# Loads begun one after the other: the order and the waits of the SyncE queue in a one-core RWKV, gMLP and channel-mix kernel

## The chip, the core and the metric

The kernel runs on one core of a Trainium2 chip. It is one launch: a program for five engines that meet at semaphores. TensorE multiplies and transposes, VectorE (DVE in the rows) and ScalarE (ACT) do the elementwise work and read TensorE's results out of PSUM, GpSimd (POOL) does small products, and SyncE (SP) issues the DMAs. The metric is the device time in microseconds. Before the change, three runs gave 374.21, 377.70 and 377.75 us, median 377.7 us.

## The reference

Three parts follow each other, all in float32.

```
attention:  B=2, H=8, S=768, D=48; for t in range(S):
    y[t]  = r[t] . (state + (u*k[t]) outer v[t])
    state = w[t][:, None] * state + k[t] outer v[t]
gMLP:       h = gelu(x @ w_in)            (384 -> 1024, tanh form), u, v = halves of h
            v = (v - mean)/sqrt(var+1e-6) * g_ln;  v = w_sg @ v + b_sg   (768 x 768 over time)
            x = x + (u * v) @ w_out
channel mix: xk, xr = mixes of x and x shifted by one step (mu_k, mu_r)
            out = sigmoid(xr @ w_r) * (relu(xk @ w_k)**2 @ w_v)
```

Here x is y with the heads side by side: 768 steps by 384 channels for each of two batches.

## The kernel before

**Pairs and slots.** The recurrence over time is written as matmuls. The 16 (batch, head) combinations are taken as 8 pairs, q = 0 to 7. The 768 steps are 12 chunks of 64. Inside a chunk the products of r and k under the decays w are built in six levels (blocks of 1, 2, 4, up to 32 steps), which needs k and r scaled by products of w before each level. Across chunks a scan carries the 48 x 48 states. The work is laid out in 22 slots. Pair q does level l in slot 2q + l, so three pairs are in work at once, and each pair needs in order: its k, r and w turned (transposed) by TensorE and copied out by ScalarE, the six levels, `kt` (k turned back, line 1206), `u` (k times v, line 1224), the scan, `yl` (line 1235) and `y` (line 1248), and last a copy of y into `yT` (ScalarE, line 732), which SyncE stores into the half `xT` of its batch.

Slots 0 to 5 are the filling. From slot 6 on the pattern repeats every two slots: an even slot holds, on TensorE, level 4, `kt`, level 2, turn w, level 0, turn k, `u`; an odd slot holds level 5, level 3, turn r, `yl`, level 1, a turn of one row block of w_sg (line 1211) and `y`. Row blocks 0 to 3 of w_sg are turned in slots 7, 9, 11 and 13, block 4 in slot 14 between its level 2 and its level 0, block 5 in slot 15. From slot 16 on the first matmuls of the gMLP stand between the levels. After slot 21 TensorE runs the dense matmuls of both batches (lines 1287 to 1289).

**Fixed orders.** Each engine runs a list written out by hand. Nothing is decided at run time: an engine that waits at a semaphore holds up all that stands behind it on its own list.

**What is loaded.** For a pair, r, k and w come as three DMAs of 288 KB into one of three sets of buffers `raw` (line 505), and ScalarE lays them out for the turns (`tok`, line 824). v comes as four DMAs of 72 KB (line 516), with rows of 192 bytes. w_sg comes in six row blocks of 384 KB into a ring of three buffers (line 528), so block t + 3 waits until block t is turned. w_in comes in three row blocks of 512 KB (line 531). ScalarE rounds each w_in block to its high half (line 836) and VectorE subtracts to get the low half (line 982), in the slots that the tables `HIGH_SLOTS` and `LOW_SLOTS` give; in slot 13 the cast of w_in's third block stands on ScalarE ahead of the copy of w_sg's turned block 3 (line 698) and of the copy of y of pair 3 into `yT`.

**The queue of SyncE.** It issues all these DMAs in one list and waits only where a buffer has to be free or data has to be ready. It never waits for a load to land, so up to the three-buffer limit loads pile up behind each other.

Of the kernel before, what the change touches and what calls it, by code (L numbers as in the profile page):

```python
# [12 lines left out]
P = 128  # L13
# [3 lines left out]
def rwkv_gmlp_channel_mix_kernel(nc, r, k, v, w, u, w_in, g_ln, w_sg, b_sg, w_out,  # L17
# [15 lines left out]
    NP = B * H // 2  # L33
# [82 lines left out]
    def row_at(x, q):  # L116
        return ROW_JOBS.index(("row", q, x)) + 1
# [5 lines left out]
    RING = 3  # L123
    A_ZEROED, VT_ZEROED = (7, 8, 9, 10), 1
    TOKS, RAWS, LONG = 2, 3, 1
# [19 lines left out]
    def join_at(q, l):  # L145
        return JOINS.index((q, l)) + 1

    HIGH_SLOTS = {("inv", 0): 4, ("inv", 1): 5, ("inv", 2): 13, ("inu", 0): 14, ("inu", 1): 15, ("inu", 2): 16,
                  ("sg", 0): 8, ("sg", 1): 10, ("sg", 2): 12, ("sg", 3): 15, ("sg", 4): 16, ("sg", 5): 17,
                  ("out", 0): 21, ("out", 1): 21, ("out", 2): 21}  # L150
    LOW_SLOTS = {("inv", 0): 4, ("inv", 1): 5, ("inv", 2): 14, ("inu", 0): 16, ("inu", 1): 17, ("inu", 2): 17,
                 ("sg", 0): 18, ("sg", 1): 18, ("sg", 2): 19, ("sg", 3): 20, ("sg", 4): 20, ("sg", 5): 21,
                 ("out", 0): 21, ("out", 1): 21, ("out", 2): 21}
    HIGH_LIST = sorted(HIGH_SLOTS, key=HIGH_SLOTS.get)
    LOW_LIST = sorted(LOW_SLOTS, key=LOW_SLOTS.get)
    PIECES = len(HIGH_LIST)
# [4 lines left out]
    def segments(q):  # L161
        found = []
        for x in range(2):
            row = (2 * (q % PPB) + x) * D
            first = min(D, P - row % P)
            found.append((64 * x, row // P, row % P, first))
            if first < D:
                found.append((64 * x + first, row // P + 1, 0, D - first))
        return found
# [21 lines left out]
    with ExitStack() as ctx:  # L191
        def sem(name):
            return ctx.enter_context(nc.semaphore(name))

        def at(name, shape, dt, offset):
            return nc.alloc_sbuf_tensor_at(name, shape, dt, offset=offset)
# [77 lines left out]
        for s in (3, 2, 1, 0):  # L274
# [8 lines left out]
        raw = [{x: at(f"raw_{x}{s}", [P, 2 * C * D], F32, home + 8 * C * D * n) for n, x in enumerate("krw")}  # L283
               for s, home in enumerate((A0, A_sg, A_out))]
# [61 lines left out]
        raw_in = [{x: sem(f"raw_{x}_in{s}") for x in "krw"} for s in range(RAWS)]  # L346
        second_rows = sem("second_rows")
        rows_laid = sem("rows_laid")
        v_in = [sem(f"v_in{s}") for s in range(4)]
        sg_in = [sem(f"sg_in{t}") for t in range(C)]  # L350
        win_in = [sem(f"win_in{m}") for m in range(MT)]
# [78 lines left out]
        def flat(t):  # L430
            return t.ap().rearrange("p c x -> p (c x)")
# [61 lines left out]
        @block.sync  # L493
        def _(sp):
            def load_pair(q):

                b, p = q // PPB, q % PPB
                if q == RAWS + 1:
                    sp.wait_ge(second_rows, 3)
                elif q > RAWS:  # L500
                    sp.wait_ge(rows_laid, max(row_at(x, q - RAWS) for x in "krw"))
                for kind, src in (("w", w), ("k", k), ("r", r)) if q else (("k", k), ("r", r), ("w", w)):
                    to, landed = (raw[(q - 1) % RAWS][kind][:, :], raw_in[(q - 1) % RAWS][kind]) if q else (
                        flat(tok[0][kind])[:, 0:2 * C * D], tok_in[kind])
                    sp.dma_start(to.rearrange("p (x n) -> p x n", x=2),
                                 src[b, 2 * p:2 * p + 2].rearrange("x (p c) d -> p x (c d)", p=P)).then_inc(landed, 16)

            def load_v(q):
                b, p = q // PPB, q % PPB
                if q >= 4:  # L510
                    sp.wait_ge(mixed, q - 3)
                else:
                    sp.wait_ge(late_zeroed, VT_ZEROED + q)
                for x in range(2):
                    for g in range(2):
                        sp.dma_start(vt[q % 4][CHUNK[g], g, :, 64 * x:64 * x + D],
                                     v[b, 2 * p + x].rearrange("(c g p) d -> g p c d", g=2, p=CH)[g]
                                     ).then_inc(v_in[q % 4], 16)

            def store_y(q):  # L520
                sp.wait_ge(y_copied, q + 1)
                for src, m, dst, n in segments(q):
                    sp.dma_start(xT[q // PPB][dst:dst + n, m, :], yT[src:src + n, :]).then_inc(yt_stored, 16)

            def load_sg(t):
                if t >= RING:
                    sp.wait_ge(turned, turn_at[("sg", t - RING)] + 1)
                sp.dma_start(sgn[:, t % RING, :], w_sg[t * P:(t + 1) * P, :]).then_inc(sg_in[t], 16)

            def load_win(m):  # L530
                sp.dma_start(win_raw[:, m, :], w_in[m * P:(m + 1) * P, :]).then_inc(win_in[m], 16)

            def load_last_of_mlp():
                with nc.allow_non_contiguous_dma(reason="a few hundred words of parameters"):
                    sp.dma_start(gcol[:, :], g_ln.rearrange("(t p) -> p t", p=P)).then_inc(params_in, 16)
                    sp.dma_start(muk[:, :], mu_k.rearrange("(t p) -> p t", p=P)).then_inc(params_in, 16)
                    sp.dma_start(mur[:, :], mu_r.rearrange("(t p) -> p t", p=P)).then_inc(params_in, 16)
                sp.wait_ge(rows_laid, max(row_at(x, 2 * RAWS) for x in "krw"))
                sp.dma_start(wout_raw[:, :, :], w_out.rearrange("(m p) f -> p m f", p=P)).then_inc(wout_in, 16)

            load_pair(0)
            load_pair(1)
            load_pair(2)
            load_pair(3)
            load_win(0)
            load_v(0)
            load_win(1)
            load_pair(4)
            load_sg(0)
            load_v(1)  # L550
            load_pair(5)
            load_sg(1)
            load_win(2)
            load_v(2)
            load_pair(6)
            load_sg(2)
            load_v(3)
            load_pair(7)
            for q in range(NP):
                store_y(q)  # L560
                if q + 4 < NP:
                    load_v(q + 4)
                if q < RING:
                    load_sg(RING + q)
                if q == RING:
                    load_last_of_mlp()
            sp.wait_ge(turned, turn_at[("r", NP - 1)] + 1)
            sp.dma_start(bbc[:, :], b_sg.rearrange("(a s) -> a s", a=1).broadcast_to([P, S])).then_inc(bias_in, 16)

            sp.wait_ge(made, group_at[("U", 1, FT * 2 - 1)] + 1)  # L570
            for m in range(MT):
                sp.dma_start(wk_raw[:, m, :], w_k[m * P:(m + 1) * P, :]).then_inc(wk_in[m], 16)
            sp.wait_ge(made, group_at[("G", 1, FT * 2 - 1)] + 1)
            sp.dma_start(wr_raw[:, :, :], w_r.rearrange("(m p) f -> p m f", p=P)).then_inc(wr_in, 16)
            sp.wait_ge(g_made, 2 * FT * 2)
            sp.dma_start(wv_raw[:, :, :], w_v.rearrange("(m p) f -> p m f", p=P)).then_inc(wv_in, 16)
            for b in range(B):
                for j in range(C):
                    n = b * C + j
                    sp.wait_ge(o_made, n + 1)  # L580
                    sp.dma_start(out[b, j * P:(j + 1) * P, :], ot[n % 3][:, :]).then_inc(o_out[n % 3], 16)
            for x in range(3):
                sp.wait_ge(o_out[x], 16 * (2 * C // 3))
# [80 lines left out]
        def _(act):  # L664
# [162 lines left out]
            def high_half(piece):  # L827
                kind, n = piece
                _, source, hi = halves(piece)
                if kind == "sg":  # L830
                    if n == 0:
                        act.wait_ge(rows_laid, max(row_at(x, 2 + RAWS) for x in "krw"))
                    act.wait_ge(copied, turn_at[("sg", n)] + 1)
                else:
                    act.wait_ge(wout_in if kind == "out" else win_in[n], 16)
                nc.scalar.copy(hi, source).then_inc(w_high, 1)

            for slot in range(SLOTS):
                for job in act_jobs(slot):
# [10 lines left out]
                    elif job[0] == "high":  # L850
                        for piece in HIGH_LIST:
                            if HIGH_SLOTS[piece] == slot:
                                high_half(piece)
# [40 lines left out]
        def _(dve):  # L894
# [214 lines left out]
            for slot in range(SLOTS):  # L1109
# [19 lines left out]
                for piece in LOW_LIST:  # L1129
                    if LOW_SLOTS[piece] == slot:  # L1130
                        low_half(piece)
# [277 lines left out]
```

## Time and profile before

| what | value |
|---|---|
| median of three runs | 377.7 us (374.21 to 377.75) |
| the profiled execution | 378.42 us, its span 376.7 us |
| TensorE busy | 359.4 us (95%), 4909 matmuls and 4909 weight loads |
| VectorE, ScalarE, GpSimd busy | 236.2, 180.3, 73.8 us |
| chain that ended last | TensorE 89%, "issue" 4%, ScalarE 3%, VectorE 2%, DMA 1% |
| TensorE clock, mean | 0.98 of full |
| DMA | 23.73 MB, of it 11.64 MB in the first 60 us |

The profiled execution stands 0.7 us above the median. "Issue" is idle time that no recorded event ends. The time from 0 to about 153 us is the recurrence, with the first gMLP matmuls from 115 us on; from there to the end TensorE has dense matmuls only. In the timeline a row merges instructions of one line; in brackets stands the idle time of the engine before the row and what ended it. DMA issues are on SPq, and what a DMA needs from its issue to its landing is told apart from how long the issue takes.

### The profile page before, as it was taken

The page shows a single profiled execution, that of the slowest core. Times are in us where ns is not written, and L with a number is a line of the kernel's source. Part 1 is how long each engine was busy: PE and PEld are TensorE (multiplying, and loading weights), DVE is VectorE, ACT ScalarE, POOL GpSimd, SP SyncE. Part 2 cuts the span into 40 slices and gives each one's busy share as a digit, 9 for nine tenths or more (in the row PEclk, how much of TensorE's full clock was granted, in tenths as well). Part 3 has the DMA queues.
Part 4 walks back from the last instruction along what each step waited for, and adds up shares of the span by engine and source line. Part 5 has one row for each costly group of instructions (what it writes and reads, how often), then busy time and mean ns, then how long its engine had stood idle before and what let it go on. Part 6 is the DMA issues. An engine that isn't in the chain of part 4 may idle for free.

```text
span 376.7 us, 11220 instructions
## 1 busy us (share of the span) xinstructions
PE 359.4 (95%) x4909; PEld 334.9 (89%) x4909; DVE 236.2 (63%) x399; ACT 180.3 (48%) x310; POOL 73.8 (20%) x113
## 2 busy tenths in 40 slices
PE   8888898999988999999999999999999999999996
PEld 6766787888866889999899999999999999999996
DVE  5887578688886688675453679788953116752111
ACT  3755367577575457611240681388738003753000
POOL 6860102102000000000000026039600001851000
PEclk9998599999999999999999999999999999999999
DMA  7699704224340110200000040050000111000011
GB/s 237 221 266 274 187 3 108 53 60 111 66 117 6 34 25 11 75 2 0 0 2 0 2 167 3 14 217 2 0 2 0 44 42 42 2 0 2 21 58 48
DMA packets 27776, 23.73 MB, mean 63 GB/s; under 512 B 15696, under 2 KB 25296, under 8 KB 27728
## 3 DMA queue, kind: packets, MB, share of 16 engines
q1 hardware_dynamic: 27312, 23.02, 21.4%
q8 instruction: 39, 0.64, 0.7%
q14 instruction: 9, 0.07, 0.1%
q10 hardware_dynamic: 416, 0.00, 0.1%
HBM read 18.29 MB, written 2.36 MB: 55 GB/s over the span
## 4 chain that ended last, share of the span: by engine, by line
PE 89%; issue 4%; ACT 3%; DVE 2%; DMA 1%; ACTq 0%; POOL 0%; DVEq 0%; POOLq 0%
PE ps L1287 22%; PE ps L1289 21%; PE ps L1288 21%; PE ps L1277 9%; PE ps L1201 5%; PE ps L1224 3%; PE ps L1248 2%; PE ps L1206 2%; PE ps L1235 2%; DMA ucol<-in_u_dram 1%; PE ps L1211 1%; PE ps L1256 1%; ACT yT L732 1%; ACT tok_k L824 1%; ACT kU L684 0%
## 5 line engine op out<-in xcount | busy, mean ns | idle before, releaser
L660 POOL TENSOR_TENSOR sq_f<-sq_f 128x384 f32<-128x384 f32 x32 | 33.8, 1071 | 74.9 <-ACT sq_f L802 74.8
L1277 PEld LDWEIGHTS ps<-r,kT 48*64 48x64 f32 x1920 | 33.0, 137 | 11.8 <-issue 9.1
L1277 PE MATMUL ps<-r,kT 48*64 48x32 f32 x1920 | 37.4, 222 | 3.9 <-issue 3.7
L1096 DVE TENSOR_TENSOR ot<-ps,ee 128x384 f32<-128x384 f32 x12 | 6.7, 557 | 54.6 <-PE ps L1289 54.6
L1081 DVE TENSOR_TENSOR sq_l<-sq_f,sq_h 128x384 fp32r<-128x384 f32 x32 | 27.7, 864 | 10.4 <-ACT sq_h L807 10.4
L1288 PE MATMUL ps<-xk_l,wk_h 128*128 128x384 f32 x96 | 32.2, 335 | 0.0
L1289 PE MATMUL ps<-xk_h,wk_l 128*128 128x384 f32 x96 | 32.2, 335 | 0.0
L1287 PE MATMUL ps<-xk_h,wk_h 128*128 128x384 f32 x96 | 32.2, 335 | 0.0
L1289 PE MATMUL ps<-wv_h,sq_l 128*128 128x384 f32 x96 | 32.1, 334 | 0.0
L1287 PE MATMUL ps<-wv_h,sq_h 128*128 128x384 f32 x96 | 32.1, 334 | 0.0
L1288 PE MATMUL ps<-wv_l,sq_h 128*128 128x384 f32 x96 | 32.1, 334 | 0.0
L1288 PE MATMUL ps<-wsg_l,vn_h 128*128 128x384 f32 x96 | 32.1, 334 | 0.0
L1289 PE MATMUL ps<-wsg_h,vn_l 128*128 128x384 f32 x96 | 32.1, 334 | 0.0
L1287 PE MATMUL ps<-wsg_h,vn_h 128*128 128x384 f32 x96 | 32.1, 334 | 0.0
L929 DVE TENSOR_TENSOR kT<-kT,wb 112x384 f32<-112x384 f32 x40 | 22.4, 560 | 13.5 <-PE ps L1277 13.4
L955 DVE COPY_PREDICATED aT<-mask,ps 128x384 f32<-128x384 int8 x40 | 26.5, 663 | 0.0
L779 ACT CAST g_h<-uT 128x384 fp32r<-128x384 f32 x16 | 8.2, 514 | 32.9 <-DVE uT L1048 32.9
L936 DVE TENSOR_TENSOR r<-r,wb 112x384 f32<-112x384 f32 x40 | 22.2, 555 | 0.0
L655 POOL TENSOR_TENSOR wk_l<-wk_raw,wk_h 128x1024 fp32r<-128x1024 f32 x3 | 8.2, 2776 | 67.3 <-ACT wk_h L880 67.3
L807 ACT CAST sq_h<-sq_f 128x384 fp32r<-128x384 f32 x32 | 16.3, 509 | 6.6 <-POOL sq_f L660 6.3
L612 POOL TENSOR_TENSOR wb<-wb 112x192 f32<-112x192 f32 (+3 forms) x32 | 11.8, 378 | 37.8 <-DVE r L936 37.5
L1287 PEld LDWEIGHTS ps<-wv_h,sq_h 128*128 128x128 f32 x96 | 18.0, 188 | 0.0
(158 smaller groups left out, 905.9 us busy)
## 6 DMA issues: line engine op xcount, KB each, us to landing
vt<-in_v_dram SPq DMA_DIRECT2D x32, 72.0 KB, 4.3
sgn<-in_moe_w_sg_dram SPq DMA_DIRECT2D x6, 384.0 KB, 4.8
out_dram<-ot SPq DMA_DIRECT2D x12, 192.0 KB, 1.9
raw_w<-in_w_dram SPq DMA_DIRECT2D x7, 288.0 KB, 6.1
raw_k<-in_k_dram SPq DMA_DIRECT2D x7, 288.0 KB, 5.8
raw_r<-in_r_dram SPq DMA_DIRECT2D x7, 288.0 KB, 6.2
xT<-yT SPq DMA_DIRECT2D x12, 144.0 KB
win_raw<-in_moe_w_in_dram SPq DMA_DIRECT2D x3, 512.0 KB, 7.3
```

Source lines behind the costliest of these rows:

```text
L612: nc.gpsimd.tensor_tensor(blocks(q, 2 * h), pair_of(h, 0, q), pair_of(h, 1, q), ALU.mult).then_inc(w_joined, 1)
L660: nc.gpsimd.tensor_tensor(t, t, t, ALU.mult).then_inc(k_sq, 1)
L807: nc.scalar.copy(sq_h[:, f, c], sq_f[:, f, c]).then_inc(k_high, 1)
L929: nc.vector.tensor_tensor(t, t, pair_of(h, 1, q).unsqueeze(2).broadcast_to([ROWS, S // (2 * h), h]), ALU.mult).then_inc(k_scaled, 1)
L936: nc.vector.tensor_tensor(t, t, pair_of(h, 0, q).unsqueeze(2).broadcast_to([ROWS, S // (2 * h), h]), ALU.mult).then_inc(r_scaled_dve, 1)
L955: ins = nc.vector.copy_predicated(right(aT[q % 4][:, :, :, :].rearrange("p x c t -> p (x c t)"), h), mask[:, l - 1, 0:CH // 2].unsqueeze(1 ...
L1081: nc.vector.tensor_tensor(sq_l[:, f, c], sq_f[:, f, c], sq_h[:, f, c].bitcast(F32), ALU.subtract).then_inc(k_low, 1)
L1201: ins = nc.tensor.transpose(six_apart(dst[0:ROWS], c), tok[q % TOKS][kind][:, c, 0:ROWS], ident[:, :])
L1277: ins = nc.tensor.matmul(to[CHUNK[g], (x * C + c) * cols:(x * C + c + 1) * cols], kU[lo:hi, s] if l == 0 else kT[q % 4][lo:hi, s], rU[lo:h ...
L1287: nc.tensor.matmul(acc, ah, bh, start=(i == 0), stop=False)
L1288: nc.tensor.matmul(acc, ah, bl, start=False, stop=False)
L1289: ins = nc.tensor.matmul(acc, al, bh, start=False, stop=(i == n - 1))
```

## The change

SyncE's list is put in another order, and each of most loads is followed by a wait for its landing (`landed`) before the next instruction is issued. The loading functions return the semaphore and value that say so; for a pair it is that of its last DMA, r. The first two pairs are still issued without a wait, the wait after pair 2 stands ahead of pair 3. The stores of y stand between the loads, each behind the load in front of it. Two w_in blocks move to later slots on ScalarE and VectorE: block 0 from slot 4 to 6 (high half) and 7 (low half), block 1 from slot 5 to 10 and 11. Nothing is computed in another way.

```diff
-    HIGH_SLOTS = {("inv", 0): 4, ("inv", 1): 5, ("inv", 2): 13, ...
+    HIGH_SLOTS = {("inv", 0): 6, ("inv", 1): 10, ("inv", 2): 13, ...
-    LOW_SLOTS = {("inv", 0): 4, ("inv", 1): 5, ("inv", 2): 14, ...
+    LOW_SLOTS = {("inv", 0): 7, ("inv", 1): 11, ("inv", 2): 14, ...
...
+            def landed(load):
+                sp.wait_ge(*load)
...
             load_pair(0)
             load_pair(1)
-            load_pair(2)
-            load_pair(3)
+            landed(load_pair(2))
+            landed(load_pair(3))
+            landed(load_v(0))
+            landed(load_pair(4))
             load_win(0)
-            load_v(0)
-            load_win(1)
-            load_pair(4)
-            load_sg(0)
-            load_v(1)
-            load_pair(5)
+            landed(load_sg(0))
+            landed(load_v(1))
+            landed(load_pair(5))
+            landed(load_pair(6))
+            store_y(0)
             load_sg(1)
-            load_win(2)
-            load_v(2)
-            load_pair(6)
+            landed(load_v(2))
+            landed(load_win(1))
+            store_y(1)
+            landed(load_pair(7))
             load_sg(2)
-            load_v(3)
-            load_pair(7)
-            for q in range(NP):
+            landed(load_v(3))
+            store_y(2)
+            load_v(4)
+            landed(load_sg(3))
+            landed(load_win(2))
+            load_v(5)
+            landed(load_sg(4))
+            store_y(3)
+            load_v(6)
+            landed(load_sg(5))
+            load_last_of_mlp()
+            store_y(4)
+            load_v(7)
+            for q in range(5, NP):
                 store_y(q)
-                if q + 4 < NP:
-                    load_v(q + 4)
-                if q < RING:
-                    load_sg(RING + q)
-                if q == RING:
-                    load_last_of_mlp()
```

Two places of the order carry the prediction. The first is on SyncE, from the store of y of pair 2 to that of pair 3. Before (`xT<-yT` is a store of y, `vt` is v, `sgn` is a w_sg block; a bracket names the semaphores waited for):

```order
L523 DMA xT_78<-yT 48x768 [waits y_copied]
L523 DMA xT_78<-yT 16x768
L523 DMA xT_78<-yT 32x768
L516 DMA vt_93<-in_v_dram 64x6x48 [waits mixed]
L516 DMA vt_93<-in_v_dram 64x6x48 x3
L528 DMA sgn<-in_moe_w_sg_dram 128x768 [waits turned]
L523 DMA xT_78<-yT 48x768 [waits y_copied]
```

The same stretch of the change, where line numbers of the loads are 1 to 3 higher:

```order
L525 DMA xT_78<-yT 48x768 [waits y_copied,v_in3]
L525 DMA xT_78<-yT 16x768
L525 DMA xT_78<-yT 32x768
L517 DMA vt_101<-in_v_dram 64x6x48 [waits mixed]
L517 DMA vt_101<-in_v_dram 64x6x48 x3
L530 DMA sgn<-in_moe_w_sg_dram 128x768 [waits turned]
L534 DMA win_raw<-in_moe_w_in_dram 128x1024 [waits sg_in3]
L517 DMA vt_97<-in_v_dram 64x6x48 [waits mixed,win_in2]
L517 DMA vt_97<-in_v_dram 64x6x48 x3
L530 DMA sgn<-in_moe_w_sg_dram 128x768 [waits turned]
L525 DMA xT_78<-yT 48x768 [waits y_copied,sg_in4]
```

Before, w_sg block 5 was the last thing between the two stores. Now blocks 3 and 4 of w_sg, w_in block 2 and v of pairs 4 and 5 are, with a wait for a landing ahead of w_in, ahead of v of pair 5 and ahead of the store.

The second is on ScalarE in slots 4 and 5, where k of pair 3 has just been copied. Before:

```order
L685 COPY kT3_92<-ps 112x384
L836 CAST win_h_49<-win_raw_51 128x512 [waits win_in0]
L824 COPY tok_w0_113<-raw_w0_116 128x12x48 [waits turned,raw_w_in0]
L824 COPY tok_k0_111<-raw_k0_114 128x12x48 [waits turned,raw_k_in0]
L673 COPY rU_107<-ps 112x384 [waits turned]
```

And of the change (ScalarE's lines are 15 higher there):

```order
L700 COPY kT3_92<-ps 112x384
L839 COPY tok_w0_113<-raw_w0_116 128x12x48 [waits turned,raw_w_in0]
L839 COPY tok_k0_111<-raw_k0_114 128x12x48 [waits turned,raw_k_in0]
L688 COPY rU_107<-ps 112x384 [waits turned]
```

The cast of w_in's first block is gone from there, and with it the subtraction on VectorE that waited for it. TensorE's and GpSimd's lists are as before.

## Rows read from the trace of the kernel before

**Rows 1.** Busy time in stretches: us and instructions by engine, clock granted, DMA.
```profile
26.00:37.00 11.00, 9.60 (x297) 7.59 (x297) 8.16 (x16) 5.47 (x11) 1.92 (x6) 0.84 1.08 258
37.00:48.00 11.00, 9.85 (x172) 8.42 (x168) 6.00 (x11) 3.39 (x6) 1.85 (x4) 0.53 0.69 180
70.50:83.80 13.30, 12.96 (x437) 11.07 (x437) 11.27 (x21) 9.91 (x17) 2.43 (x6) 1.00 0.34 78
...
300.00:320.00 20.00, 20.00 (x118) 20.00 (x117) 7.23 (x10) 3.28 (x5) 0.88 (x1) 1.00 0.11 40
```

**Rows 2.** The page: TensorE's instructions, and the DMA queue that carries instructions (packets, MB).
```profile
PE 359.4 (95%) x4909; PEld 334.9 (89%) x4909; DVE 236.2 (63%) x399; ACT 180.3 (48%) x310; POOL 73.8 (20%) x113
...
q8 instruction: 39, 0.64, 0.7%
```

**Rows 3.** DMA queues between 20 and 44 us.
```profile
q1 hardware_dynamic: 8714, 6.54, 103.6%
q8 instruction: 4, 0.07, 1.3%
```

**Rows 4.** The same between 68 and 92 us, with landing times (us, last number).
```profile
q8 instruction: 6, 0.10, 1.5%
...
sgn<-in_moe_w_sg_dram SPq DMA_DIRECT2D x2, 384.0 KB, 3.9
vt<-in_v_dram SPq DMA_DIRECT2D x8, 72.0 KB, 2.8
```

**Rows 5.** Timeline of TensorE: start, length, what, [idle before <-what ended it].
```profile
25.89 0.82 PE L1277 MATMUL ps<-r,kT 48*64 48x32 f32 x41 [1.13 <-issue]
26.96 1.56 PE L1277 MATMUL ps<-rU,kU 48*64 48x64 f32 x48
34.11 0.39 PE L1256 MATMUL ps<-ones 128*128 128x512 bf16 x1 [0.79 <-DVE aT L955]
36.24 0.89 PE L1277 MATMUL ps<-r,kT 48*64 48x32 f32 x45 [0.44 <-issue]
37.07 1.30 PE L1206 MATMUL ps<-ident,kT 112*128 112x112 f32 x6
43.25 1.11 PE L1277 MATMUL ps<-rU,kU 48*64 48x64 f32 x27 [1.15 <-issue]
55.72 0.79 PE L1206 MATMUL ps<-ident,kT 112*128 112x112 f32 x6 [0.23 <-ACT yT L732]
65.61 0.45 PE L1235 MATMUL ps<-aT,vt 64*48 64x64 f32 x14 [1.58 <-issue]
70.49 0.79 PE L1206 MATMUL ps<-ident,kT 112*128 112x112 f32 x6 [0.23 <-ACT yT L732]
83.77 0.80 PE L1206 MATMUL ps<-ident,kT 112*128 112x112 f32 x6 [0.23 <-ACT yT L732]
```

**Rows 6.** The chain of waits between 24 and 37 us: start, length, what.
```profile
31.39 0.51 ACT win_h L836
```

**Rows 7.** Timeline of SyncE: stores of y of pair 2, then v and w_sg.
```profile
83.74 1.89 SPq L523 DMA_DIRECT2D xT<-yT  x3
85.67 3.20 SPq L516 DMA_DIRECT2D vt<-in_v_dram  x4
88.92 0.62 SPq L528 DMA_DIRECT2D sgn<-in_moe_w_sg_dram  x1
```

**Rows 8.** The page: w_r's load, its size and landing time.
```profile
wr_raw<-in_moe_w_r_dram SPq DMA_DIRECT2D x1, 576.0 KB, 4.0
```

**Rows 9.** Timeline of TensorE: the turns of w_sg's blocks 2, 4 and 5.
```profile
80.66 0.85 PE L1211 MATMUL ps<-ident,sgn 128*128 128x128 f32 x6
...
98.61 0.87 PE L1211 MATMUL ps<-ident,sgn 128*128 128x128 f32 x6
...
106.41 0.88 PE L1211 MATMUL ps<-ident,sgn 128*128 128x128 f32 x6
```

**Rows 10.** Timeline of ScalarE in slot 13: w_in's third block, then y of pair 3.
```profile
92.67 0.62 ACT L836 CAST win_h<-win_raw 128x512 fp32r<-128x512 f32 x1
...
96.20 0.80 ACT L732 COPY yT<-ps 112x768 f32<-112x768 f32 x1 [0.57 <-PE ps L1248]
```

More of the change, by code:

```diff
@@ L146, in join_at @@
         return JOINS.index((q, l)) + 1
-    HIGH_SLOTS = {("inv", 0): 4, ("inv", 1): 5, ("inv", 2): 13, ("inu", 0): 14, ("inu", 1): 15, ("inu", 2): 16,
+    HIGH_SLOTS = {("inv", 0): 6, ("inv", 1): 10, ("inv", 2): 13, ("inu", 0): 14, ("inu", 1): 15, ("inu", 2): 16,
                   ("sg", 0): 8, ("sg", 1): 10, ("sg", 2): 12, ("sg", 3): 15, ("sg", 4): 16, ("sg", 5): 17,
                   ("out", 0): 21, ("out", 1): 21, ("out", 2): 21}
-    LOW_SLOTS = {("inv", 0): 4, ("inv", 1): 5, ("inv", 2): 14, ("inu", 0): 16, ("inu", 1): 17, ("inu", 2): 17,
+    LOW_SLOTS = {("inv", 0): 7, ("inv", 1): 11, ("inv", 2): 14, ("inu", 0): 16, ("inu", 1): 17, ("inu", 2): 17,
                  ("sg", 0): 18, ("sg", 1): 18, ("sg", 2): 19, ("sg", 3): 20, ("sg", 4): 20, ("sg", 5): 21,
@@ L502, in load_pair @@
                 for kind, src in (("w", w), ("k", k), ("r", r)) if q else (("k", k), ("r", r), ("w", w)):
-                    to, landed = (raw[(q - 1) % RAWS][kind][:, :], raw_in[(q - 1) % RAWS][kind]) if q else (
+                    to, signal = (raw[(q - 1) % RAWS][kind][:, :], raw_in[(q - 1) % RAWS][kind]) if q else (
                         flat(tok[0][kind])[:, 0:2 * C * D], tok_in[kind])
                     sp.dma_start(to.rearrange("p (x n) -> p x n", x=2),
-                                 src[b, 2 * p:2 * p + 2].rearrange("x (p c) d -> p x (c d)", p=P)).then_inc(landed, 16)
+                                 src[b, 2 * p:2 * p + 2].rearrange("x (p c) d -> p x (c d)", p=P)).then_inc(signal, 16)
+                return signal, 16 * ((q - 1) // RAWS + 1)
             def load_v(q):
@@ L518, in load_v @@
                                      ).then_inc(v_in[q % 4], 16)
+                return v_in[q % 4], 64 * (q // 4 + 1)
             def store_y(q):
@@ L528, in load_sg @@
                 sp.dma_start(sgn[:, t % RING, :], w_sg[t * P:(t + 1) * P, :]).then_inc(sg_in[t], 16)
+                return sg_in[t], 16
             def load_win(m):
                 sp.dma_start(win_raw[:, m, :], w_in[m * P:(m + 1) * P, :]).then_inc(win_in[m], 16)
+                return win_in[m], 16
+            def landed(load):
+                sp.wait_ge(*load)
             def load_last_of_mlp():
```

## The prediction

> **What bounds the kernel now.** I read the busy time by stretches first. Late in the program TensorE is busy for all of its time, 20.00 of 20.00 us [rows 1]; nothing there can hide a delay or use up a gain, so what the first 115 us win or lose goes to the end one for one. In the repeating part of the recurrence it is busy 12.96 of 13.30 us [rows 1], so there too a stop of TensorE costs its length. Only the filling and the slots just behind it run below that: between 26 and 48 us the granted clock averages 0.84 and then 0.53 of full [rows 1], that is, part of the time at the lower level, 1.2 GHz in place of 2.4.
>
> I went to TensorE's timeline for what happened there. Pair 0's `kt` starts at 37.07, pair 1's at 55.72, pair 2's and 3's at 70.49 and 83.77 [rows 5]: the same list of work takes 18.65 us first and 13.28 us in the repeating part, so 5.37 us too much. Idle times that nothing recorded ends stand in the middle of a block of equal matmuls: 1.13 us before 25.89, 0.44 before 36.24, 1.15 before 43.25, 1.58 before 65.61 [rows 5]. No semaphore can stop a block in its middle. I counted matmuls along the timeline between these stops: 252, 126 and 630, each a multiple of 126. The program has 4909 matmuls and as many weight loads, and the instruction queue carried 39 packets with 0.64 MB [rows 2]: 9818 / 39 = 252 instructions, 126 matmuls, of a packet of 16 KB. So TensorE stops where a packet of its own instructions is not there yet. Between 20 and 44 us, when loads take all 16 DMA engines (103.6%), 4 packets came, one in 6.0 us [rows 3]; between 68 and 92 us 6 came, one in 4.0 us [rows 4]. Loads piled up by SyncE delay instructions. The clock fell right behind two of these stops.
>
> **Part 1, what the filling gains.** Fewer loads are in flight: no more than a pair (864 KB) or a w_in with a w_sg block (896 KB).
>
> (a) The instruction stops at 25.89, 36.24 and 43.25 sum to 2.7 us. Bounds: 0, if a single load in flight delays a packet as much, and 2.7. The row at 65.61 shows that a stop of 1.58 us comes even where only v and one w_sg block are under way, so not all will go. I take two thirds, 1.8.
>
> (b) The lower clock. In the first stretch 16% of 11 us is 1.8 us lost at most; in the second the pair's 5.37 us less its 1.15 us stop leaves 4.2. Together 6.0 at most, 0 if the clock falls all the same. The stops in front of it shrink, but pairs 5 and 6 are now loaded just where the clock was low, so I take 60%, 3.6.
>
> (c) The casts that leave slots 4 and 5: w_in's cast is a piece of 0.51 us on the chain [rows 6], VectorE's subtraction waits for it, and TensorE then waits 0.79 us for VectorE [rows 5]. Its worth is 0.5 to 1.2; I take 0.8. At their new places ScalarE and VectorE are busy 9.91 and 11.27 of 13.30 us [rows 1]; the idle rest hides half a microsecond each; uncovered they would cost 0.6 each.
>
> Sum 6.2 us, bounds 0.5 and 9.9. Loads needed in the filling have room: by the landing times below pair 3 lands some 4 us ahead of its use, pairs 4 and 5 a few.
>
> **Part 2, what the waits cost later.** Here I count from S, the start of the store of y of pair 2 (83.74), and take TensorE's and ScalarE's rows as distances from S. A v load issues in 2.7 to 3.2 us, lands 2.8 us after its last issue; w_sg lands 3.9 us after its issue [rows 4]; w_in's 512 KB, between w_sg's 384 KB and w_r's 576 KB (4.0) [rows 8], in 3.9.
>
> w_sg block 2: now behind the landing of pair 7, which is issued 1.9 us behind the store of y of pair 1 (one pair period before, 70.46), so at 72.4. Three DMAs of together 864 KB: not less than w_r's 4.0, and I take 5.5. Landed at 77.9, block 2 at 81.8; TensorE wants it at 80.66 [rows 9]. Bounds 0 and 1.9; I take 0.8, since the issue from three DMAs may land sooner.
>
> w_sg block 3: store, v of pair 4, issue at S + 5.2 [rows 7], landed S + 9.1. TensorE wants it one pair period behind block 2, 80.66 + 13.28, S + 10.2: no cost.
>
> w_in block 2: issued only then, landed at S + 13.1. ScalarE comes to the cast at S + 8.93 [rows 10] and stands. Behind it are the cast, the copy of w_sg block 3 and the copy of y, together 2.0 us, ending at S + 15.2. Before, y was out at 97.0, S + 13.2 [rows 10]. TensorE's next `kt` waits for exactly this copy: 2.0 us.
>
> w_sg block 4: v of pair 5 waits for w_in, 2.7 us of issues, block 4 issued at S + 15.9, landed S + 19.8. TensorE wants it at 98.61, S + 14.9 [rows 9], now S + 16.9 by the stop just told: 2.9 us. Before, this block was loaded two pairs earlier.
>
> w_sg block 5: behind the store of y of pair 3 (1.3) and v of pair 6 (2.8), landed S + 27.9; wanted at 106.41 [rows 9], S + 22.7 + 4.9: 0.3 us.
>
> Behind a stop of nearly 3 us the clock may fall as it did behind the smaller ones: 1.6 us (the stretch at 26 us lost 1.8 at most; bounds 0 and the 4.2 of the other).
>
> Sum 0.8 + 2.0 + 2.9 + 0.3 + 1.6 = 7.6 us, bounds 4.9 and 11.6. The store of y of pair 3 goes out 7 us late but is wanted for x only after slot 14, which has moved too; v of pairs 5 to 7 has more than 8 us of room.
>
> **The sum.** 7.6 - 6.2 = 1.4 us more. Against the profiled execution, 378.4, that is 379.8; it stands 0.7 above the median of the runs, 377.7, from which I predict **379.1 us**.
>
> **A page against the row.** The rows say that a packet of instructions late by up to 1.58 us stops TensorE. The Trainium skill, "Runtime: NRT & Kernel Launch", section "Instruction fetch mechanics", says blocks of 256 instructions are fetched ahead while the engine works and that crossing a block's edge is mostly hidden. The block size agrees with the 252 counted; "mostly hidden" does not agree with the stops. By that rule (a) would be 0.
>
> **Rivals.**
> A, slower (0.29): the clock falls in the filling all the same, because pairs 5 and 6 are now in flight while packets for slots 6 and 7 are due. For it: the stop at 65.61 under light load, and full clock is lost after stops of about 1 us. Against it: the DMA engines are then idle part of the time. Gain 2.6, cost 7.6: 377.7 + 5.0 = 382.7. It decides once less than 1.2 of the 6.0 us of clock come back; then the loss passes 1%.
> B, faster (0.25): the filling gets all its clock and stops back (9.9 us) and the late stop of block 4 costs no clock (6.0): 373.8, or 371.4 if w_in lands early enough to halve its stop and the next. For it: the pair period of 13.28 us is reached under a third of the DMA load [rows 1].
> C (0.08): the stops are something else than late instructions, and a shallower queue changes nothing but (c), as by the page's rule above. Gain 0.8, cost 7.6: 384.5. Against it: the count of 126 and the 6.0 against 4.0 us a packet.
> The forecast itself has 0.38. Of its width about 0.02 falls over each 1% bound. A is slower than 381.5 for nine tenths, C wholly, B is faster than 373.9 for four fifths.
>
> **Numbers.** One percent, 3.8 us, is what a measurement can tell from no change. Faster 0.20 + 0.02 = 0.22; slower 0.26 + 0.08 + 0.02 = 0.36; within 0.42. The range takes in B but for its far end, and A and C with 1.5 us above C's value: 372 to 386.
>
> **What would show it.** Right in part 1: between 20 and 44 us 5 or 6 instruction packets, `kt` of pair 1 near 49.5 in place of 55.72, clock 1.00 over most of 26 to 48 us. Right in part 2: ScalarE idle some 4 us ahead of the cast of w_in's third block, ended by its DMA; TensorE idle 2 to 3 us before the turn of w_sg block 4, ended by its DMA; the distance from `kt` of pair 3 to that of pair 4 about 15.3 in place of 13.28 us. Wrong if w_in block 2 lands before ScalarE comes to it, if w_sg loads land in under 3 us when alone, or if the low clock simply moves to another place of the filling.

## The result, and the profile after

The change makes the kernel slower: median 385.06 us (383.95 to 387.74, four runs) against 376.91 us (374.21 to 377.75, four runs), a ratio of 1.0239 with a 95% interval of 1.0158 to 1.0321. Ratios, here and below, are of the runs within 1.5% of the fastest of their kernel; medians are of all runs. The profiled execution took 386.13 us with a span of 384.4, against 378.42 and 376.7 before: 7.7 us more.

Where it went can be read off one kind of instruction, `kt`, which TensorE does once for each pair (line 1206 before [rows 5], line 1221 in the change). TensorE's timeline of the change, pairs 0 to 5: start, length, what, and in brackets the idle time before it.

```profile
34.37 0.79 PE L1221 MATMUL ps<-ident,kT 112*128 112x112 f32 x6
...
50.61 0.79 PE L1221 MATMUL ps<-ident,kT 112*128 112x112 f32 x6 [0.23 <-ACT yT L747]
...
67.22 0.79 PE L1221 MATMUL ps<-ident,kT 112*128 112x112 f32 x6 [0.23 <-ACT yT L747]
...
83.98 1.38 PE L1221 MATMUL ps<-ident,kT 112*128 112x112 f32 x6
...
101.21 0.79 PE L1221 MATMUL ps<-ident,kT 112*128 112x112 f32 x6 [0.23 <-ACT yT L747]
...
118.23 0.80 PE L1221 MATMUL ps<-ident,kT 112*128 112x112 f32 x6 [0.23 <-ACT yT L747]
```

Against before, where they start at 37.07, 55.72, 70.49 and 83.77, with 97.05 and 110.44 for pairs 4 and 5, the change is 2.7 us ahead, 5.1 ahead, 3.3 ahead, 0.2 behind, 4.2 behind and 7.8 behind. The filling gains 5.1 us; the next four pairs take 16.6, 16.8, 17.2 and 17.0 us where before took 14.8, 13.3, 13.3 and 13.4, and lose 12.9. Behind them the difference stays at 7.7 to 7.8 to the end.

The stops of TensorE in that part, from the same timeline:

```profile
60.74 0.45 PE L1250 MATMUL ps<-aT,vt 64*48 64x64 f32 x14 [1.26 <-issue]
...
79.28 1.02 PE L1226 MATMUL ps<-ident,sgn 128*128 128x128 f32 x6 [1.67 <-DMA sgn<-in_moe_w_sg_dram]
...
105.11 1.51 PE L1226 MATMUL ps<-ident,sgn 128*128 128x128 f32 x6 [2.28 <-DMA sgn<-in_moe_w_sg_dram]
```

The first is a late packet of instructions, as at the same matmul before (14 left, [rows 5]). The other two are w_sg blocks 2 and 4 that land too late, and the profile names the DMA. Together 5.2 us, of which the first stood there before, at 1.58. Most of the 12.9 is something else. From `kt` of pair 1 to `kt` of pair 5 both kernels load the same 1733 weights into TensorE. Before:

```profile
55.72:110.44 54.72, 50.16 (x1733) 42.94 (x1733) 45.42 (x81) 37.66 (x59) 8.50 (x22) 1.00 0.36 84
```

The change:

```profile
50.61:118.23 67.62, 59.73 (x1732) 51.62 (x1733) 45.89 (x82) 38.05 (x60) 8.49 (x22) 0.82 0.42 104
```

TensorE is idle for 7.89 us in place of 4.56, 3.3 more, and busy for 59.73 us in place of 50.16, 9.6 more, with the same work. The 9.6 us are the clock, 0.82 for 1.00. Stretches of the change: us and instructions of TensorE's matmuls and weight loads, VectorE, ScalarE, GpSimd, then the granted clock, DMA share, GB/s.

```profile
26.00:37.00 11.00, 9.44 (x301) 7.81 (x290) 9.84 (x20) 5.18 (x10) 1.84 (x5) 0.93 0.47 126
37.00:48.00 11.00, 10.88 (x287) 9.16 (x286) 7.78 (x15) 6.23 (x11) 2.44 (x6) 0.76 0.56 164
57.00:70.50 13.50, 12.00 (x376) 10.17 (x368) 8.63 (x18) 7.31 (x12) 0.57 (x2) 0.87 0.26 68
70.50:83.80 13.30, 11.29 (x328) 9.85 (x328) 8.71 (x15) 8.32 (x15) 2.43 (x6) 0.85 0.46 123
83.80:97.10 13.30, 13.30 (x306) 11.28 (x304) 8.42 (x16) 7.04 (x13) 2.09 (x5) 0.64 0.45 118
97.10:110.50 13.40, 10.67 (x298) 9.55 (x298) 7.21 (x13) 4.62 (x7) 0.78 (x3) 0.75 0.39 87
```

In the filling the clock is better than before (0.93 and 0.76 against 0.84 and 0.53 [rows 1]); behind it, where before had 1.00 throughout, no stretch has it. From 83.8 to 97.1 TensorE is busy for every microsecond and does 306 matmuls in the time in which before did 437 [rows 1]. Narrower stretches show when the clock was at the lower level:

```profile
62.80:66.10 3.30, 3.30 (x54) 2.97 (x53) 1.77 (x3) 1.37 (x2) 0.00 (x0) 0.50 0.00 0
66.30:79.70 13.40, 11.15 (x390) 9.43 (x381) 11.30 (x21) 8.95 (x15) 2.43 (x6) 1.00 0.52 138
79.90:93.40 13.50, 13.50 (x245) 11.87 (x246) 5.01 (x10) 6.85 (x11) 1.86 (x4) 0.50 0.33 78
93.60:103.60 10.00, 8.79 (x344) 7.47 (x336) 8.50 (x17) 5.79 (x9) 1.01 (x4) 1.00 0.48 123
103.80:110.50 6.70, 5.39 (x98) 4.88 (x98) 1.97 (x4) 1.32 (x2) 0.00 (x0) 0.50 0.32 72
```

Where it was full, from 66.30 to 79.70, TensorE was busy 11.15 us for 390 matmuls, no slower than before's 12.96 for 437 [rows 1]. It fell behind the stop at 60.74, behind that at 79.28, and within the last microseconds of the one that ended at 105.11.

The DMA queues of the change between 20 and 44 us, and the instruction queue between 68 and 92 us:

```profile
q1 hardware_dynamic: 3759, 3.03, 45.0%
q8 instruction: 5, 0.08, 1.2%
```

```profile
q8 instruction: 4, 0.07, 1.1%
```

The loads' share in the filling fell from 103.6% to 45.0% [rows 3]. TensorE got 5 packets of instructions there for 4, and between 68 and 92 us 4 for 6 [rows 4]. These counts tell how fast TensorE used its list up; how long a packet takes to come is told behind e7_shift.

### The profile page after: what moved, and what is told of

Read it like the earlier page. It is cut to its first block, busy times and chain, and to the rows that moved or that the text cites. A ratio compares the mean times of both kernels' runs of the same rounds, so it can differ in the third digit from the quotient of the medians.

```text
span 384.4 us, 11230 instructions
## 1 busy us (share of the span) xinstructions
PE 365.2 (95%) x4909; PEld 340.5 (89%) x4909; DVE 237.5 (62%) x399; ACT 180.2 (47%) x310; POOL 74.6 (19%) x113
## 4 chain that ended last, share of the span: by engine, by line
PE 80%; DMA 7%; issue 3%; SPq 3%; POOL 2%; ACT 2%; DVE 2%; ACTq 0%; DVEq 0%; POOLq 0%
PE ps L1302 21%; PE ps L1304 21%; PE ps L1303 21%; PE ps L1292 5%; DMA sgn<-in_moe_w_sg_dram 3%; PE ps L1263 3%; PE ps L1239 2%; PE ps L1216 2%; SPq L517 2%; POOL wb L627 1%; PE ps L1226 1%; DMA raw_r<-in_r_dram 1%; DMA ucol<-in_u_dram 1%; PE ps L1250 1%; POOL vt L663 1%
## 5 line engine op out<-in xcount | busy, mean ns | idle before, releaser
L1292 PEld LDWEIGHTS ps<-r,kT 48*64 48x64 f32 x1920 | 34.3, 141 | 9.8 <-issue 6.8
L1292 PE MATMUL ps<-r,kT 48*64 48x32 f32 x1920 | 38.6, 226 | 2.4 <-issue 2.4
L944 DVE TENSOR_TENSOR kT<-kT,wb 112x384 f32<-112x384 f32 x40 | 23.3, 584 | 17.4 <-PE ps L1292 17.2
L951 DVE TENSOR_TENSOR r<-r,wb 112x384 f32<-112x384 f32 x40 | 23.0, 576 | 0.0
L1302 PEld LDWEIGHTS ps<-wsg_h,vn_h 128*128 128x128 f32 x96 | 18.0, 188 | 0.0
```

What stands on the lines that cost most here:

```text
L944: nc.vector.tensor_tensor(t, t, pair_of(h, 1, q).unsqueeze(2).broadcast_to([ROWS, S // (2 * h), h]), ALU.mult).then_inc(k_scaled, 1)
L951: nc.vector.tensor_tensor(t, t, pair_of(h, 0, q).unsqueeze(2).broadcast_to([ROWS, S // (2 * h), h]), ALU.mult).then_inc(r_scaled_dve, 1)
L1292: ins = nc.tensor.matmul(to[CHUNK[g], (x * C + c) * cols:(x * C + c + 1) * cols], kU[lo:hi, s] if l == 0 else kT[q % 4][lo:hi, s], rU[lo:h ...
L1302: nc.tensor.matmul(acc, ah, bh, start=(i == 0), stop=False)
```

## The experiments

**How the times are compared.** The kernel before itself runs from 374 to 389 us, and its time follows the time a run spends at the lower clock. For each run I work out that time as 2 x (1 - mean granted clock) x span: 13.6 us in the profiled execution before, 31.5 in that of the change. A least-squares fit over 128 runs with a recorded clock (those of the table and e7_shift), one common slope and one constant for each kernel, gives **0.35 us (95%: 0.31 to 0.39) per microsecond at the lower clock**. "At equal clock" below is the difference of the constants; single runs scatter around the fit by 1.7 us, so of four runs it is good to about 1.7 us, of ten to about 1.2. The fit takes in all of these runs. Its before are the 55 runs beside e1_slots to e9_thin_before; of the four beside the change only one has a recorded clock. Against those 55 the change would be 2.0 + 0.35 x (29.2 - 20.5) = 5.0 us slower, not the 8.2 measured beside its own four.

| kernel | median us | ratio to before, 95% | mean us at lower clock | at equal clock |
|---|---|---|---|---|
| before | 376.9 to 381.7, in four sets of runs | 1 | 20.5 | 0 |
| the change | 385.06 | 1.0239 (1.0158 to 1.0321) | 29.2 | +2.0 |
| e1_slots | 378.79 | 0.9967 (0.9915 to 1.0019) | 17.9 | 0.0 |
| e2_early | 379.70 | 1.0029 (0.9979 to 1.0079) | 15.5 | +1.5 |
| e3_late | 385.63 | 1.0214 (1.0128 to 1.0300) | 26.9 | +3.1 |
| e4_nowait | 381.12 | 1.0007 (0.9957 to 1.0058) | 19.3 | +0.8 |
| e5_warm | 387.80 | 1.0258 (1.0180 to 1.0336) | 22.2 | +6.9 |
| e6_ahead | 379.96 | 1.0062 (1.0026 to 1.0098) | 15.2 | +1.5 |
| e7_shift_timed | 381.72 | 0.9994 (0.9940 to 1.0049) | 22.9 | +0.2 |
| e8_thin_ahead | 376.83 | 0.9836 (0.9747 to 0.9925) | 14.0 | -0.5 |
| e9_thin_before | 377.88 | 0.9810 (0.9705 to 0.9914) | 15.5 | -0.3 |

**e1_slots**, the tables alone.

```diff
-    HIGH_SLOTS = {("inv", 0): 4, ("inv", 1): 5, ...
+    HIGH_SLOTS = {("inv", 0): 6, ("inv", 1): 10, ...
-    LOW_SLOTS = {("inv", 0): 4, ("inv", 1): 5, ...
+    LOW_SLOTS = {("inv", 0): 7, ("inv", 1): 11, ...
```

> The kernel before with nothing but the two w_in blocks moved to their later slots; SyncE's list as before. Theory W (the late waits for w_sg blocks 2 and 4 and the low clock behind them make the change slow, while a shallower queue in the filling makes it fast): the casts are worth 0.5 to 1.2 us, so 376 to 377 against 377 before, kt of pair 0 near 36 in place of 37.07, the stops in mid-block still there. Rival S (the slots of the casts, now among the repeating slots, cost the time): 380 or more.

Measured: ratio 0.9967, 0.0 at equal clock. The 0.79 us wait for VectorE is gone from TensorE's timeline, but the packet stop remains (25.41, 1.40 us), and `kt` of pair 0 came at 38.38, not 36. The moved casts neither cost nor bring anything measurable, and rival S falls. The difference is good to 1.1 us, so my term (c), 0.8, is not seen but not excluded either.

**e2_early**, the early waits alone.

```diff
             landed(load_pair(6))
             store_y(0)
             load_sg(1)
-            landed(load_v(2))
-            landed(load_win(1))
-            store_y(1)
...
+            load_v(2)
+            load_sg(2)
+            load_win(1)
+            load_v(3)
+            load_pair(7)
+            load_win(2)
+            load_v(4)
+            load_sg(3)
+            for q in range(1, NP):
+                store_y(q)
...
```

> The change up to the landing of pair 6, and behind it the loads without a wait for a landing, each w_sg block a pair earlier as before. Theory W: the 5 us gained up to kt of pair 1 stay (kt of pair 1 at 50.6), no stop at w_sg blocks 2 and 4, a pile of loads between 50 and 62 us costs 1 to 3 us there: 371 to 375. Rival P (landing waits as such, early ones too, are what costs): 380 or more.

Measured: 379.70 us, 1.0029; no faster than before. `kt` of pair 1 came at 48.48, 7.2 us ahead of before. In the profiled execution the gain was then lost in the pile. TensorE's timeline:

```profile
48.48 0.79 PE L1217 MATMUL ps<-ident,kT 112*128 112x112 f32 x6 [0.23 <-ACT yT L743]
...
61.44 0.69 PE L1246 MATMUL ps<-aT,vt 64*48 64x64 f32 x14 [4.00 <-issue]
62.07 1.03 PE L1267 MATMUL ps<-ones 128*128 128x512 bf16 x2
63.04 1.51 PE L1288 MATMUL ps<-r,kT 48*64 48x32 f32 x48
```

At the matmul where the other kernels stop for 0.6 to 1.6 us, 14 ahead of the end of `yl`, this one stops for 4.00 us, with its loads piled up (2.92 MB between 48 and 62 us), and then works at the lower clock:

```profile
60.00:69.70 9.70, 8.26 (x163) 6.84 (x162) 1.95 (x3) 2.49 (x4) 0.00 (x0) 0.53 0.70 205
69.70:77.50 7.80, 7.80 (x124) 6.64 (x124) 4.03 (x7) 2.81 (x6) 1.86 (x4) 0.50 0.55 125
```

This execution took 384.36 us, 4.7 above the median; what the others lose at this stop no trace tells. The 371 to 375 of theory W was missed. Neither theory had it: the early waits do bring their time, as W says, and the sum is no faster, for another reason than P's.

**e3_late**, the late waits alone: the waits of the loads up to pair 6 taken out of the change.

```diff
             load_pair(1)
-            landed(load_pair(2))
-            landed(load_pair(3))
-            landed(load_v(0))
-            landed(load_pair(4))
+            load_pair(2)
+            load_pair(3)
+            load_v(0)
+            load_pair(4)
...
-            landed(load_pair(6))
+            load_pair(6)
             store_y(0)
```

> The change without its early waits: loads up to pair 6 are issued as the buffers allow, and from the store of y of pair 0 on SyncE's list is that of the change with its waits. Theory W: kt of pair 1 back near 54 to 55.7, and the late loss of 12 us in full: 387 to 390. If instead the loads in flight have no part in the filling's gain, the time is that of the change, 385.

Measured: 385.63 us, 1.0214, the same as the change. `kt` of pair 1 at 54.15, so the early waits do carry the filling's gain, as theory W says; but its 387 to 390 was missed, and the time is that of the other guess. The late half alone makes the kernel about 2% slower; the early half's gain doesn't show in the total. It also shows the wait that the change's own profile hides. ScalarE and TensorE of e3_late:

```profile
99.23 0.62 ACT L851 CAST win_h<-win_raw 128x512 fp32r<-128x512 f32 x1 [4.80 <-DMA win_raw<-in_moe_w_in_dram]
```

```profile
101.30 1.38 PE L1221 MATMUL ps<-ident,kT 112*128 112x112 f32 x6 [2.21 <-ACT yT L747]
```

**e4_nowait**, the order of the change with no waits.

```diff
-            landed(load_pair(2))
+            load_pair(2)
...
-            landed(load_sg(5))
+            load_sg(5)
```

> The order of the change with all waits for landings taken out. Theory W: w_sg block 2 is issued 5 us earlier and block 4 6 us earlier, so neither stops TensorE; the filling has fewer loads than before in its pile, but no pacing, so 2 to 4 of the 5 us of gain: 372 to 377. Rival O (the order, the stores of y behind other loads, is what costs, not the waits): 382 or more.

Measured: 381.12 us, 1.0007 (0.9957 to 1.0058), within what before does. No w_sg block stops TensorE. So the order by itself costs no more than 0.6%, where the change with its waits loses 2.4%; rival O falls. The hoped-for 2 to 4 us did not come: with nothing pacing the loads the packet stops in the filling are as long as before's (1.51 us before 30.18 and 2.26 before 36.29).

**e5_warm**, matmuls in the two stops.

```diff
                 else:
+                    keep_warm(turn, {2: 7, 4: 10}.get(q, 0))
                     pe.wait_ge(sg_in[q], 16)
```

> The change, with matmuls on a constant tile put into the two stops: 7 of 512 columns ahead of the wait for w_sg block 2, 10 ahead of that for block 4; their results are overwritten. Theory W (a stop costs its length and then the low clock behind it): the stops stay, the clock falls less often behind them, so less low time a run than the change's mean of 29 us and 1.5 to 5 us off the change: 380 to 384. Rival L (the low clock costs nothing that the stops don't): 385 to 387, as the change or slower by the added matmuls.

Measured: 387.80 us, 2.7 us slower than the change. The lower clock's time fell as theory W says, from 29.2 to 22.2 us a run, which by the slope is worth 2.5 us, but the constant rose by 4.9. In the profile the ten matmuls were issued at the lower clock and took 3.75 us, starting at 99.72, behind a 2.10 us stop for the copy of y, and a stop of 2.48 us for w_sg block 5 came behind them. Here, filling a wait whose length isn't known cost more than the clock that it held. The time lies outside both theories' ranges, and the run separates stop from clock only through the fit.

**e6_ahead**, all waits kept, the late loads begun earlier.

```diff
             store_y(0)
             load_sg(1)
             landed(load_v(2))
-            landed(load_win(1))
+            load_win(1)
+            landed(load_sg(2))
             store_y(1)
             landed(load_pair(7))
-            load_sg(2)
+            load_sg(3)
             landed(load_v(3))
             store_y(2)
+            landed(load_win(2))
             load_v(4)
-            landed(load_sg(3))
-            landed(load_win(2))
-            load_v(5)
             landed(load_sg(4))
             store_y(3)
-            load_v(6)
+            load_v(5)
             landed(load_sg(5))
...
```

> Landing waits kept early and late, but w_sg blocks 2 to 5 and w_in block 2 are begun one y store ahead of where the change has them. Theory W: kt of pair 1 near 50, no stop at w_sg blocks, the packet stop in yl of pair 1 under 1.6 us, low clock no more than before: 370 to 376 against 379 before on a chip as in the last runs. Rival P (every landing wait costs, wherever it stands): 382 or more.

Measured: 379.96 us over 12 runs, 1.0062 (1.0026 to 1.0098). No w_sg stop is left, the lower clock's time is halved against the change (15.2 for 29.2 us), and 5.1 us of the change's median are gone, by the ratios 1.8 of its 2.4%: the late landings and what follows them are most of the loss. But it is not 370 to 376. Its profile, its fastest run (376.28 us), has full clock almost throughout, and `kt` of pair 1 at 48.19; yet its pairs take 14.7 to 15.6 us, not 13.3. TensorE stops for packets in each:

```profile
58.04 0.45 PE L1251 MATMUL ps<-aT,vt 64*48 64x64 f32 x14 [1.56 <-issue]
...
66.67 0.56 PE L1293 MATMUL ps<-rU,kU 48*64 48x64 f32 x18 [0.70 <-issue]
71.80 0.53 PE L1293 MATMUL ps<-r,kT 48*64 48x32 f32 x18 [1.41 <-issue]
...
88.30 0.33 PE L1251 MATMUL ps<-aT,vt 64*48 64x64 f32 x5 [1.12 <-issue]
92.65 0.65 PE L1293 MATMUL ps<-r,kT 48*64 48x32 f32 x27 [0.17 <-issue]
96.85 0.38 PE L1293 MATMUL ps<-rU,kU 48*64 48x64 f32 x9 [0.45 <-issue]
101.28 0.39 PE L1293 MATMUL ps<-r,kT 48*64 48x32 f32 x3 [1.46 <-issue]
```

These are 6.9 us between 50 and 102 us; the trace of before has 1.6 us of such stops there, those of the other kernels, e8_thin_ahead's aside, 1.9 to 4.5. A pair of the repeating part holds 437 matmuls [rows 1], 3.5 packets, so at full speed a packet lasts 3.8 us. Loads that before crowded into the filling are spread here over the pairs, where each delay of a packet stops TensorE.

**e7_shift** and **e7_shift_timed**, the kernel before with ten small matmuls at its start: are the stops really the ends of packets?

```diff
             keep_warm(level_banks[0], 6)
+            for _ in range(10):
+                nc.tensor.matmul(level_banks[0][:, 0, 0:64], ones[:, 0:P], ones[:, 0:64], start=True, stop=True)
```

> The kernel before with ten more small matmuls (64 columns of a constant tile) at its start. If TensorE's stops in mid-block fall where a packet of 252 of its instructions ends, all stops move ten matmuls earlier in the list: the one in yl of pair 1 leaves 24 matmuls of that block in place of 14, the one in level 0 of pair 3 leaves 37 in place of 27. If they come from loads or buffers, they stay at the same matmul. Time within 1% of before.

Measured: the stop in `yl` of pair 1 moved by exactly ten matmuls.

```profile
62.00 0.57 PE L1235 MATMUL ps<-aT,vt 64*64 64x64 f32 x24 [1.11 <-issue]
```

24 are left in place of 14. In level 0 of pair 3 there was no stop this time. The one that in e2_early and e6_ahead leaves 27 matmuls of the next levels left 37 here, and the first one, ahead of the last 41 of a level of pair 1 before [rows 5], now stands ten matmuls earlier, with two transposes of w left. Two more, against the stops of e6_ahead at 71.80 and 88.30 (18 and 5 left):

```profile
73.86 0.66 PE L1277 MATMUL ps<-r,kT 48*64 48x32 f32 x28 [0.44 <-issue]
...
90.36 0.45 PE L1235 MATMUL ps<-aT,vt 64*64 64x64 f32 x15 [0.79 <-issue]
```

The stops belong to places in the instruction list, 126 matmuls apart. The time was 376.29 us in this one run.

**How a packet comes.** The traces also keep the transfer of each 16 KB packet by itself. I compared it with the moment at which TensorE enters the packet before it, in all profiles but e5_warm's. A transfer takes 0.9 to 2.1 us, 1.1 in the middle. Behind every packet stop of over 0.3 us TensorE goes on 1.2 to 1.7 us after the transfer has ended. What differs is when it begins. In the four profiles with the order of loads of before (before, e1_slots and the two of e7_shift) that is on average 1.8 to 2.9 us after TensorE has entered the packet before, at most 3.3 to 4.2, between 20 and 48 us, and 1.1 to 1.4 us between 50 and 102 us. In the filling of the change it is 1.8 and at most 2.8. Ahead of the stop of 4.00 us in e2_early it was 4.15. It is never more than 0.7 us before TensorE has entered the packet before, so a packet is fetched while the one before it is worked through, not earlier. An estimate from these numbers: 1.2 (the trace of before) + 1.1 + 1.4 = 3.7 us in the pairs of before, just under the 3.8 that a packet lasts. With the 1.7 us that e6_ahead has there, it is 4.2, and TensorE stops.

> The kernel of e7_shift again, timed. The packets end ten matmuls earlier in the list, which moves the stops but adds or removes none for sure: within 1% of before (375 to 382). If the place of the packets in the list matters as much as the loads, it differs from before by 2 us or more at the same low clock time.

Measured over ten runs: 0.9994, +0.2 us at equal clock. Where the packets end makes no difference beyond the error of 1.1 us.

**e8_thin_ahead** and **e9_thin_before**, e6_ahead and before with v of pairs 2 to 7 cut to a sixth. These two kernels leave out the rest of v, so their y is not the reference's.

```diff
+                cs = C if q < 2 else 1
...
-                        sp.dma_start(vt[q % 4][CHUNK[g], g, :, 64 * x:64 * x + D],
-                                     v[b, 2 * p + x].rearrange("(c g p) d -> g p c d", g=2, p=CH)[g]
+                        sp.dma_start(vt[q % 4][CHUNK[g], g, 0:cs, 64 * x:64 * x + D],
+                                     v[b, 2 * p + x].rearrange("(c g p) d -> g p c d", g=2, p=CH)[g][:, 0:cs, :]
```

> The kernel of e6_ahead with v of pairs 2 to 7 cut to one of its six parts (the rest of v is not loaded there, the number of DMAs and of waits stays). Theory D (spread loads, most of all v with its rows of 192 bytes, delay TensorE's instruction packets in the repeating part, where a packet lasts no longer than its fetch): the stops in mid-block between 50 and 102 us, 6.7 us in e6_ahead's profile, fall below 3.5, and the time falls 2 to 4 us below e6_ahead's 380. Rival R (TensorE uses its instructions up faster than even an unloaded queue brings them): the stops stay within 1 us of 6.7 and the time stays at 379 to 381.

Measured: 376.83 us, 2.0 us below e6_ahead at equal clock, good to about 1.8. TensorE's stops in the same 52 us, and one behind them:

```profile
53.84 1.48 PE L1294 MATMUL ps<-r,kT 48*64 48x32 f32 x86 [0.55 <-issue]
57.55 0.45 PE L1252 MATMUL ps<-aT,vt 64*48 64x64 f32 x14 [0.72 <-issue]
...
70.11 0.53 PE L1294 MATMUL ps<-r,kT 48*64 48x32 f32 x18 [1.14 <-issue]
...
85.52 0.33 PE L1252 MATMUL ps<-aT,vt 64*48 64x64 f32 x5 [0.37 <-issue]
...
97.14 0.30 PE L1294 MATMUL ps<-r,kT 48*64 48x32 f32 x3 [0.91 <-issue]
...
107.56 2.02 PE L1241 MATMUL ps<-vt,ktok 128*64 128x96 f32 x24 [2.74 <-issue]
```

3.7 us in place of 6.9, with the load queue's share down from 46.6% to 35.4% between 50 and 102 us. Theory D wanted less than 3.5, and the packet at 107.56, just behind, came 2.74 us late, so that up to 112 us it is 6.4 in place of 7.9. A packet's transfer begins 1.5 us after TensorE has entered the one before, in place of 1.7. Rival R's unchanged stops are not seen; theory D is favoured but not proven, by one trace a kernel and a time that fits it with four runs.

> The kernel before with the same cut of v. Theory D: a smaller pile in the filling and lighter pairs behind it, kt of pair 1 before 54 and a time 2 to 5 us under that of before. Rival R: within 1 us of before.

Measured: 377.88 us, ratio 0.9810, but -0.3 at equal clock; the difference is nearly all lower-clock time (15.5 us a run against 25.7 of before beside it), which four runs don't settle. `kt` of pair 1 at 55.09, not before 54, and the packet stops between 50 and 102 us are 2.1 us against 1.6 in the trace of before: v alone is not what makes the filling's pile, a miss for theory D there. No run gave TensorE fewer packets for the same work, which would test the packets' part directly.

## Why the prediction was right or wrong

The range held the time (385.06 in 372 to 386) and the direction of the sum was right, but its size was not: 1.4 us were forecast and 8 came. "Within 1%" was called likeliest, and slower by over 1% is what happened. That the range held is luck: it reached so far only to take in rival C, whose mechanism is refuted below.

**What bounds the kernel** held. A late packet of instructions stops TensorE: e7_shift moved a stop by ten matmuls, e2_early made it 4.00 us, and the transfers show each stop ending 1.2 to 1.7 us after its packet came. One of the grounds given for it was misread: 6.0 and 4.0 us a packet are how fast TensorE used packets up, not how long one takes to come; the later begin of the transfer in the filling, 2.9 against 1.2 us in the trace of before, is what carries it. The page's rule weighed in the prediction, from the Trainium skill, "Runtime: NRT & Kernel Launch", section "Instruction fetch mechanics", is right on the block and wrong here on "mostly hidden", and rival C falls with it; that its 384.5 is the nearest of all the prices is chance.

**Part 1**, 6.2 us: at `kt` of pair 1 the change was 5.1 us ahead. (a) was 1.8 and stops of 0.38 and 1.17 us remained, before 28.54 and 33.55, of 2.7: 1.2 gained. (b) was near: the lower clock took 0.07 x 11 and 0.24 x 11 us of full clock instead of 0.16 and 0.47 of it [rows 1], half given back. (c), 0.8, isn't seen in e1_slots (0.0, good to 1.1). That the filling's gain goes to the end one for one was wrong in part. e2_early and e6_ahead were 7 us ahead at pair 1 and no faster at the end. What the filling no longer loads is loaded in the repeating part, where I had counted on landing times only and not on TensorE's packets. That part has almost no room: 3.8 us to use a packet up, about 3.7 for the next to be ready.

**Part 2**. The upper bound of the sum, 11.6, should be 11.3 by the bounds given. w_sg block 2: 0.8 forecast, 1.67 measured, inside its bounds; block 2 landed 3.5 us after its issue, sooner than I took, but pair 7 in front of it needed 6.5 us from its first issue (69.1) to its landing (75.6), where I had 5.5. w_sg block 4: 2.9 forecast, 2.28 measured. w_in block 2: 2.0 forecast, 0 in the change's profile, where TensorE had been slowed so far by its clock (83.8 to 97.1) that the load landed just in time (ScalarE cast it at 96.97, it had landed at 96.6); where that did not happen the term was right, 2.21 us in e3_late with ScalarE idle for 4.80. w_sg block 5: 0.3 forecast, 0 measured.

**The step that failed is the clock behind the stops**, sized at 1.6 us after one stop. From `kt` of pair 1 to that of pair 5 it cost 9.6 us: TensorE was busy so much longer for the same matmuls, with some 24 us at the lower level. Idle time grew by 3.3 us there, less than the 6.0 forecast for the stops. With the 3.6 given back in the filling I had a net gain of 2.0 from the clock; 17.9 us more at it in all (31.5 against 13.6) at 0.35 are 6.3 us lost, a difference of 8.3 on one term. It is more than the error of the sum: at equal clock the change is only 2.0 us slower (7.7 - 6.3 = 1.4 in the profiled pair of executions). I had taken the clock as the consequence of one stop and priced it from one stretch. All three stops, at 60.7, 79.3 and 105.1, went with a fall of the clock (see the stretches above). The change and e3_late, with the late waits as they are, spent 29 and 27 us a run at it, all others of the list 14 to 23. Rival A named the clock, but in the filling; its price of 382.7 was nearer than mine, its place wrong.

What decides whether the clock falls after a stop, and how long it stays low, is open. The stop of 1.26 us at 60.74 in the change was followed by it, that of 1.58 at 65.61 before [rows 5] and those of 1.56 and 1.41 in e6_ahead (58.04 and 71.80) were not. The time at the lower clock varied from run to run of one kernel, from 6.7 to 44.9 us for the kernel before. That is also why no variant here is shown faster than before with the whole of v: e6_ahead's best run, 376.28, is within before's spread.

## What to carry to other kernels

Pacing loads by their landing puts the issuing queue's latency into the chain of whoever needs the next load; begin each load a full period ahead of its use, or keep the wait off the queue that others need. Before moving loads out of a crowded start, ask what the later part has to spare, instructions on their way included: a list of short matmuls may use them up just as fast as they come. And price a stop of TensorE not by its length alone but with the clock that falls behind it, counted over many runs.

## What the runs showed of the hardware

- Instructions for TensorE come in packets of 252, about 16 KB, one ahead of the one in work. A packet that is late stops it in the middle of a block of matmuls, in these profiles mostly for 0.2 to 2.3 us, once for 2.74 (e8_thin_ahead) and once for 4.00 (e2_early, behind a pile of loads).
- The lower clock costs 0.35 us a microsecond in this kernel by the fit, and about 0.4 in the change from `kt` of pair 1 to that of pair 5 (9.6 of 24 us), not the half that work bound by TensorE alone would lose. That VectorE and the packets set part of the pace is a guess; no run tests it.
- With v, in rows of 192 bytes, cut to a sixth, the packet stops between 50 and 102 us were 3.7 for 6.9 us. Bytes in that stretch fell by 22% (6.43 to 5.04 MB) and the queue's share by 24% (46.6% to 35.4%), but in e8_thin_ahead w_out's 768 KB fell into it too. The Trainium skill, "DMA: Bandwidth & Descriptors", section "Specifications", wants pieces of 512 bytes and more for full rate; these two shares don't show a lower rate of the short ones, so that point stays open here.
- TensorE can be busy for all of its time and still be at the lower clock: 13.50 of 13.50 us at 0.50, with 245 matmuls, where before did 437 in 13.30 us [rows 1].
